# The order of VectorE's five operations in a rational activation's unit

## The edit

The operations of a unit stay the same. The three that end unit u-1 are issued in a row, and behind them the two that begin unit u; each still waits for what it reads.

```diff
                     scaled = mark(V.scalar_tensor_tensor(top_, g[:, e % RG, :], coef[:, 0:1], r, ALU.add, ALU.mult))
+                    dve.wait_ge(dve_step, scaled)
+                    product = mark(V.scalar_tensor_tensor(r, quad[:, turn(m, e), :], 1.0 + EPS, r, ALU.add, ALU.mult))
+                    dve.wait_ge(dve_step, product)
+                    V.scalar_tensor_tensor(g[:, e % RG, :], r, 2.0, top_, ALU.subtract, ALU.mult).then_inc(g_ready, 1)
                 if ahead:
                     dve.wait_ge(poly_ready, unit_of(n, f) + 1)
                     p = g[:, f % RG, :]
                     squared = mark(V.tensor_tensor(p, p, pH[f % 2][:, :], ALU.mult))
-                if behind_it:
-                    dve.wait_ge(dve_step, scaled)
-                    product = mark(V.scalar_tensor_tensor(r, quad[:, turn(m, e), :], 1.0 + EPS, r, ALU.add, ALU.mult))
-                if ahead:
                     dve.wait_ge(dve_step, squared)
                     V.scalar_tensor_tensor(p, p, coef[:, 1:2], pH[f % 2][:, :], ALU.add, ALU.mult).then_inc(h_used, 1)
-                if behind_it:
-                    dve.wait_ge(dve_step, product)
-                    V.scalar_tensor_tensor(g[:, e % RG, :], r, 2.0, top_, ALU.subtract, ALU.mult).then_inc(g_ready, 1)
```

## What the kernel has to compute

```python
def _moe_ref(x, w_in, w_out, a, b):          # x 3072 x 384, w_in 384 x 2048, w_out 2048 x 384
    h = x @ w_in
    h2 = h * h
    h3 = h2 * h
    P = a[0] + a[1] * h + a[2] * h2 + a[3] * h3
    Q = 1.0 + np.abs(b[0]) * np.abs(h) + np.abs(b[1]) * h2
    g = P / (Q + 1e-06)
    return (g @ w_out).astype(np.float32)
```

## The kernel as it stood

| | before |
|---|---|
| time, median of 3 runs | 1056.16 us (1055.94 to 1057.66) |
| time of the profiled execution | 1057.18 us |
| its span in the trace | 1055.2 us |
| mean granted clock of TensorE | 0.866 of full speed |
| busy: PE / DVE / ACT / POOL | 708.0 / 761.7 / 577.4 / 422.8 us |
| mean of L1486, L1490, L1493, L1496 | 747, 680, 688, 741 ns, 96 of each |
| VectorE idle ahead of L1486 | 123.8 us, 123.0 of it until ScalarE's pR (L1390) |
| TensorE idle ahead of L1655 | 1.8 us in 288 matmuls |

### Its profile

The page is one execution under the profiler, slowest core; times in us unless marked ns, Lnnn a source line. Parts: engine busy times, 40 slices in busy tenths (PEclk is TensorE's granted clock), DMA queues, the critical chain, the costliest instruction groups (busy, mean ns, idle before and its releaser), DMA issues. The chain is left out here.

```text
span 1055.2 us, 12448 instructions
## 1 busy us (share of the span) xinstructions
PE 708.0 (67%) x4052; PEld 597.7 (57%) x4053; DVE 761.7 (72%) x1079; ACT 577.4 (55%) x848; POOL 422.8 (40%) x470
## 2 busy tenths in 40 slices
PE   0000169635761774883999989989989989989425
PEld 0000148535761673782787867868768768767324
DVE  4858978989898866761888578668768659757462
ACT  4131393325431423562889659759859849847312
POOL 0031032047706710003566447437537537537132
PEclk9999985757866896896999989989989989989658
DMA  7200203222002212612000000001001000000630
GB/s 224 89 5 3 89 2 111 105 60 94 19 16 61 94 35 60 242 42 63 1 1 31 31 1 30 31 1 30 30 0 30 30 0 1 1 31 0 238 122 2
DMA packets 56329, 54.23 MB, mean 51 GB/s; under 512 B 33169, under 2 KB 50577, under 8 KB 53841
## 3 DMA queue, kind: packets, MB, share of 16 engines
q1 hardware_dynamic: 44304, 48.00, 13.9%
q10 hardware_dynamic: 9984, 4.72, 1.9%
q0 software_dynamic: 1984, 0.81, 0.3%
HBM read 42.10 MB, written 16.57 MB: 56 GB/s over the span
## 5 line engine op out<-in xcount | busy, mean ns | idle before, releaser
L1310 POOL TENSOR_TENSOR quad<-quad,hsq 128x512 f32<-128x512 f32 x96 | 127.2, 1325 | 184.3 <-ACT hsq L1371 179.2
L1486 DVE SCALAR_TENSOR_TENSOR num<-g,coef,pR 128x512 f32<-128x512 f32 x96 | 71.7, 747 | 123.8 <-ACT pR L1390 123.0
L886 PE MATMUL pT<-ident,tilde 128*96 128x128 f32 x192 | 32.2, 314 | 183.1 <-DVE tilde L728 176.4
L1302 POOL TENSOR_TENSOR g_lo<-g,g_hi 128x512 fp32r<-128x512 f32 x96 | 124.2, 1294 | 34.5 <-ACT g_hi L1396 34.3
L1639 PE MATMUL pH<-xT_hi,w_in_hi 128*128 128x512 f32 x288 | 116.7, 405 | 20.7 <-DVE xT_lo L1593 17.4
L886 PEld LDWEIGHTS pT<-ident,tilde 128*96 128x96 f32 x192 | 23.8, 145 | 188.3 <-issue 127.3
L1370 ACT ACTIVATE quad<-pH,coef 128x512 f32<-128x512 f32 x96 | 66.1, 688 | 114.2 <-PE pH L1641 114.2
L1655 PE MATMUL pA<-g_hi,w_out_hi 128*128 128x512 f32 x288 | 122.5, 425 | 1.8 <-POOL g_lo L1302 1.8
L1657 PE MATMUL pA<-g_hi,w_out_lo 128*128 128x512 f32 x288 | 118.3, 411 | 0.0
L1656 PE MATMUL pA<-g_lo,w_out_hi 128*128 128x512 f32 x288 | 117.9, 409 | 0.0
L1641 PE MATMUL pH<-xT_hi,w_in_lo 128*128 128x512 f32 x288 | 115.0, 399 | 0.0
(11 more groups left out here) (232 smaller groups left out, 1822.8 us busy)
## 6 DMA issues: line engine op xcount, KB each, us to landing
expert_raw<-in_moe_w_dram SPq DMA_DIRECT2D x4, 1536.0 KB, 10.9
are<-in_a_re_dram SPq DMA_DIRECT2D x4, 1152.0 KB, 5.1
aim<-in_a_im_dram SPq DMA_DIRECT2D x4, 1152.0 KB, 7.6
qin<-in_q_dram SPq DMA_DIRECT2D x4, 1152.0 KB, 5.4
vt<-in_v_dram SPq DMA_DIRECT2D x24, 192.0 KB, 3.8
kin<-in_k_dram SPq DMA_DIRECT2D x4, 1152.0 KB, 7.5
x_cols<-xout ACTq DMA_DIRECT2D x48, 96.0 KB, 2.1
out_dram<-rows SPq DMA_DIRECT2D x6, 768.0 KB, 3.7
```

The lines of the kernel that those rows point to most:

```text
L1302: nc.gpsimd.tensor_tensor(g_lo[:, f % RG, :], g[:, f % RG, :], g_hi[:, f % RG, :].bitcast(f32), ALU.subtract).then_inc(g_split, 1)
L1310: nc.gpsimd.tensor_tensor(quad[:, t, :], quad[:, t, :], hsq[:, t, :], ALU.add).then_inc(quad_ready, 1)
L1486: scaled = mark(V.scalar_tensor_tensor(top_, g[:, e % RG, :], coef[:, 0:1], r, ALU.add, ALU.mult))
```

## A guess before measuring

The prediction took the stage as mostly bound by TensorE, at 4.15 us a unit. Late buffer 4.3 us plus later one-hot counts 1.8 us made 6.1 us over 1055.5 us; it forecast 1062.2 us, range 1057.5 to 1068.

## On the chip

Change in run time: +1.7%.

| | before | after |
|---|---|---|
| time, median of 4 runs each | 1056.91 us (1055.94 to 1058.96) | 1074.99 us (1074.33 to 1075.91) |
| ratio to before, 95% interval | | 1.0169 (1.0150 to 1.0188) |
| time of the profiled execution, its span | 1057.18 / 1055.2 us | 1075.91 / 1073.9 us |
| mean granted clock of TensorE | 0.866 | 0.864 |

The change makes the kernel 18 us slower. The lines of the page of after that answer to the table ahead of the prediction are these; the operations of a unit now have the lines L1486, L1488, L1490 (they end unit u-1), L1494 and L1496 (they begin unit u).

What follows compares the result with a forecast made beforehand.

Steps and rivals of the forecast that it cites:

- A unit 0.35 us longer: VectorE's five operations per unit: dependent neighbours lose their overlap, some 0.12 us a pair, so a unit costs 0.35 us more.
- The buffer 0.86 us late at five places, 4.3 us: Behind the placing of rows, the first product's buffer comes free 0.86 us late for TensorE; five places, 4.3 us.
- the 0.95: Within a unit, L1496 goes from fourth to last and frees the first product's buffer 0.95 us later.
- the 0.44 us to spare: Behind the placing before the change: buffer free at 713.17, product due at 713.61.
- The one-hot counts, each 0.35 us later, 1.8 us: TensorE waits five times, 24.1 us in all, for counts VectorE makes behind a unit; each 0.35 us later, 1.8 us.
- The other side: Earlier L1499 lets ScalarE run ahead and VectorE start sooner, absorbing the buffer wait; stays at 1055.5 us; within 0.2%: 0.18.

## Review

### Why the prediction was wrong

The prediction was 1062.2 us with a range of 1057.5 to 1068; measured were 1074.99. Its direction was right and its sum of 6.1 us was three times too small. The step that failed is the price of the late buffer behind the placing of rows: 4.3 us in the sum, 12.4 us in the runs. The transposes and TensorE's clock, 3.5 us together, were put at nothing.

**The main cause.** Behind the placing of rows VectorE has hardly any time to spare, and the new order uses it up. In the profiled executions the three units there lose 12.4 of the 19.0 us, 0.6 of it in the first group, where nothing is placed. The changed kernel with nothing moved but the placing, into idle time of VectorE ahead of the unit, took 1060.66 us beside 1057.67 of before, a ratio of 1.0020 instead of 1.0169. The same move in the old order gained nothing (1058.63 beside 1057.79 us). In the profiled executions the stage was then 1.8 us longer than before instead of 19.0. Of these 17.2 us, 9.3 came back in the three units behind the placing, and that part is shown. Another 6.4 us came back at the transposes, where TensorE's clock now fell in one group instead of five. That was not expected, and why the clock stayed is open.

**A unit 0.35 us longer.** Right: the changed unit's five starts lie 0.78, 0.73, 0.61 and 0.71 us apart, instead of 0.66, 0.60, 0.60 and 0.66, and from the first start to the last end a unit takes 3.59 us instead of 3.20 (the prediction read some 3.1). What failed is what this was taken to cost: the prediction let it delay the next unit by 0.35 us and the one-hot counts by as much. With three more waits alone, in the old order (0.45 us a unit), the kernel took 1073.97 us beside 1057.67. The delay shifts the placing's small operations so that two of them, not one, start within GpSimd's operations and end only with these. Before, one of the two started 0.11 us ahead of GpSimd's. The placing takes 3.09 to 3.15 us instead of 2.05, and this 1.1 us was in no term of the sum.

**The buffer 0.86 us late at five places, 4.3 us.** The step was right and its size wrong. The product that needs the buffer started 1.9 us late, about what the 0.35, the 0.95 and the 1.1 us make, less the 0.44 us to spare. ScalarE takes up some 0.6 us of it, since in unit 13 it rounds x and was late in any case: unit 14 lost 1.25 us in four groups and 1.98 in the last, where x is not rounded. The prediction also stopped at one unit. VectorE stays behind for two more, its splitting of x then stands against GpSimd's addition (2.69 us instead of 1.76 there), and units 15 and 0 lose 0.9 and 0.25 us. In all the three units lose 12.4 us. With two of the placing's six operations moved ahead in the changed kernel, one fell into GpSimd's work and unit 14 lost nothing in four groups and 0.6 us in the last, so the second one decides there; units 15 still lost 4.0 us, and the kernel took 1069.47 us beside 1057.79.

**The operation that frees the buffer (L1496) coming last.** Exchanging a unit's last two operations alone, with 0.12 us of lost overlap, took 1069.46 us beside 1057.67. It leads into the same trap (the placing takes 3.4 us), and so does the lost overlap; in the stage they cost 9.5 and 16.3 us alone and 19.0 together, less than their sum.

**The one-hot counts, each 0.35 us later, 1.8 us.** TensorE's waits for them rose by 2.2 us, but the units behind them lost only 1.1.

**Transposes and clock.** This was missed: the prediction had a term for the one-hot counts and none for this other work of VectorE behind a unit that TensorE waits for. The evacuation comes 0.39 us later, and TensorE's clock fell to 1.2 GHz behind the longer pause: 1.96 us in each of five groups. The lower clock behind the logits went away in four, 6.3 us, so both together are +3.5 us. No run shows why it went away there, so that this sum is small may be luck. With the evacuation alone moved ahead in the changed kernel, unit 5 (the one with the transposes) took 5.06 us instead of 8.0, the lower clock came back behind the logits in three groups, and the time was 1067.29 us. What lowers the clock at one place or the other isn't settled. With the placing moved ahead instead, the pause at the transposes was as long as after the change, and the clock fell in one group of five.

**The first units of the stage** lost 2.1 us, where TensorE waits for the buffer from the start. The prediction had no term for them. How much of it is the order's isn't shown: with the placing moved in the old order, which leaves these units as they are, they took 1.2 us less than before.

**The other side.** The operation that ends unit u-1 (L1499 before) now ends some 1 us earlier. It gave nothing back that a run shows; its reader did not wait.

### What to carry to other kernels

A small delay costs nothing while an engine has time to spare, and everything where it has none: look for the stretch in which the engine's operations follow each other without idle time, and add the delay up there over all the units until it is idle again. A short operation's time is not a constant: if some of its instances last five times as long as others, find what they wait for, and ask whether a shift of some 0.4 us moves more of them into it. Before giving up an order, see whether the extra work can go to where the engine is idle: here a move of six small operations made the order almost indifferent, though a part of that came by the clock at a place that the move does not touch.

### What the runs showed of the hardware

- In the rational stage, small operations of VectorE (0.16 to 0.2 us alone) with two inputs in SBUF last 1.0 to 1.3 us when they start within one of GpSimd's additions or splittings, and end within 0.06 us of it. So does the one that makes `slot`, with one input (1.21 us instead of 0.17). Two kinds are not held: the reductions (that of the placing took 0.19 us at 709.05 before, inside GpSimd's addition of 708.94 to 710.24) and those that read PSUM (the placing's second operation took 0.16 us at 714.98 after, inside 714.90 to 716.20). It goes both ways: GpSimd's addition took 2.66 us instead of 1.30 beside VectorE's splitting of x. The Trainium skill, "GPSIMD Engine Reference", section "8. Key points", states that GpSimd shares its SBUF interfaces with VectorE and contends with instructions of two SBUF inputs or in a 2-port mode. The trace agrees on those of two inputs, with these numbers; which mode the operation on `slot` ran in, no run here shows.
- A wait for the operation just ahead takes away the overlap of neighbours. With three such waits alone, in an unchanged order, three operations started 0.85, 0.72 and 0.73 us after the one ahead of them, instead of 0.66, 0.60 and 0.60. The Trainium skill, "VectorE: DVE Perf Modes", section "The DRAIN you can't avoid", reports eight copies that took the same time with and without a semaphore after each, and adds that a next operation that is not held starts earlier. The trace agrees with the second part; here, where neighbours overlap, the semaphore does cost time.
- The same pause of 2.04 us in brackets ahead of the transposes was followed by the lower clock in all five groups after the change, and in one of five when the placing was moved ahead. Over the eight kernels, the pauses of 2.04 to 2.11 us at this place were followed by it in 15 of 20 cases, and those of 1.65 to 1.79 us in none of 15.
